# Limiting the weight transfers under way, and twelve small fillers ahead of TensorE's first work

## The diff under test

Each block's two weight matrices are laid side by side in memory and come in one transfer. Blocks 2 to 12 of the first MLP are issued only when the block two before has landed, so that at most two are under way. The load of v, issued ahead of block 1 before, is now issued ahead of block 8. Twelve float32 matmuls of 32 columns follow the three fillers of 384 columns, which puts 48 more instructions ahead of all others on TensorE.

```diff
-FILLING = (DM, DM, DM)
+FILLING = (DM, DM, DM) + (32,) * 12
...
+W_UNDER_WAY = 2
+V_BEFORE = 8
...
             def load_weights(which, f):
-                w_in, w_out = ((w_in1, w_out1), (w_in2, w_out2))[which]
-                to = raw(which, f)
-                sp.dma_start(to[:, 0:DM], w_in[f * 128:(f + 1) * 128, :]).then_inc(ld_w[which][f], 16)
-                sp.dma_start(to[:, DM:2 * DM], w_out[f * 128:(f + 1) * 128, :]).then_inc(ld_w[which][f], 16)
+                if which == 0 and W_UNDER_WAY <= f < W_EARLY:
+                    sp.wait_ge(ld_w[0][f - W_UNDER_WAY], 16)
+                sp.dma_start(raw(which, f), (w1, w2)[which][f * 128:(f + 1) * 128, :]).then_inc(ld_w[which][f], 16)
...
             for f in range(NF):
                 if f == 1:
                     sp.wait_ge(scored[0], 3)
+                if f == V_BEFORE:
                     load_v(0)
                 load_weights(0, f)
...
-                    act.wait_ge(ld_w[which][f], 32)
+                    act.wait_ge(ld_w[which][f], 16)
...
-        "w_in1": blocks(moe_w_in[order]),
-        "w_out1": np.ascontiguousarray(moe_w_out),
-        "w_in2": blocks(moe2_w_in),
-        "w_out2": np.ascontiguousarray(moe2_w_out),
+        "w1": np.concatenate([blocks(moe_w_in[order]), moe_w_out], axis=1),
+        "w2": np.concatenate([blocks(moe2_w_in), moe2_w_out], axis=1),
```

More of the change, by code:

```diff
@@ L177, in past, with attention_mlp @@
         eng.wait_ge(sem, value)
-def attention_mlp(nc, q, q_first, a_odd, k, v, alpha, w_in1, w_out1, w_in2, w_out2, alpha2, x1, out):
+def attention_mlp(nc, q, q_first, a_odd, k, v, alpha, w1, w2, alpha2, x1, out):
     with ExitStack() as ctx:
```

## What the kernel has to compute

```python
def _attn_ref(q, k, v, alpha):
    ...
    for t in range(S):
        state = alpha[:, :, t, :, None] * state + np.einsum('bhd,bhe->bhde', k[:, :, t], v[:, :, t])
        y[:, :, t] = np.einsum('bhd,bhde->bhe', q[:, :, t], state)
    return y

# x: attention output as 3072 tokens x 384
h = x @ w_in;  x = (h - np.tanh(h)) @ w_out                                  # first MLP
h = x @ w_in2; out = (np.maximum(h, 0) + alpha2 * np.minimum(h, 0)) @ w_out2 # second MLP
```

## Where the time went without the edit

| | |
|---|---|
| median of three runs | 927.85 us |
| the profiled execution | 928.46 us |
| its span | 926.8 us |
| granted TensorE clock, mean | 1.00 |
| busy: PE, DVE, ACT, POOL | 905.6, 564.3, 327.1, 210.4 us |
| instruction queue q8 | 69 packets, 1.13 MB |

### Its profile

One profiled execution on the slowest core, in us unless ns is written; L12 is line 12 of the kernel. 1 busy time (PEld: TensorE's weight loads), 2 busy tenths in 40 slices (PEclk: granted clock), 3 DMA queues, 4 the chain that ended last, 5 costly groups with the idle time before them and its releaser, 6 DMA issues.

```text
span 926.8 us, 22784 instructions
## 1 busy us (share of the span) xinstructions
PE 905.6 (98%) x9915; PEld 744.5 (80%) x9915; DVE 564.3 (61%) x724; ACT 327.1 (35%) x536; POOL 210.4 (23%) x193
## 2 busy tenths in 40 slices
PE   5799999999999999999999999999999999999998
PEld 4588788888888888888888888888888888888886
DVE  7888857655874676487344465555555555555553
ACT  6852634254244425433444521211211211212211
POOL 7654505332350434044214410000000000000000
PEclk9999999999999999999999999999999999999999
DMA  8542073034205312420072020100100100100000
GB/s 277 150 141 98 2 208 91 3 76 143 82 3 118 135 47 59 161 81 2 2 267 75 1 69 0 37 32 0 68 0 0 68 0 0 68 0 0 35 1 34
DMA packets 24965, 61.05 MB, mean 66 GB/s; under 512 B 3216, under 2 KB 11408, under 8 KB 22352
## 3 DMA queue, kind: packets, MB, share of 16 engines
q1 hardware_dynamic: 24672, 59.07, 20.3%
q10 hardware_dynamic: 208, 0.72, 0.3%
HBM read 46.15 MB, written 9.44 MB: 60 GB/s over the span
## 4 chain that ended last, share of the span: by engine, by line
PE 95%; issue 1%; DMA 1%; DVE 1%; POOL 1%; ACT 0%; POOLq 0%; DVEq 0%
PE ph L798 28%; PE ph L746 15%; PE acc L807 14%; PE acc L811 14%; PE acc L808 14%; PE ps L567 4%; PE ps L650 1%; DMA q_early<-q 1%; PE ps L561 1%; PE ps L554 1%; PE py L650 1%; POOL k_t L1354 1%; PE ph L650 1%; PE py L729 0%; PE ps L729 0%
## 5 line engine op out<-in xcount | busy, mean ns | idle before, releaser
L1015 ACT ACTIVATE g_hi<-g 128x512 fp32r<-128x512 f32 x192 | 121.2, 631 | 423.9 <-PE acc L811 335.7
L1274 DVE TENSOR_TENSOR g_lo<-g,g_hi 128x512 fp32r<-128x512 f32 x192 | 142.0, 740 | 193.9 <-ACT g_hi L1015 193.2
L807 PE MATMUL acc<-g_hi,w_lo 128*128 128x512 f32 x576 | 226.2, 393 | 0.0
L798 PE MATMUL ph<-x_hi,w_hi 128*128 128x512 f32 x576 | 224.5, 390 | 0.2 <-DVE x_lo L1128 0.2
L808 PE MATMUL acc<-g_hi,w_hi 128*128 128x512 f32 x576 | 224.3, 389 | 0.0
L798 PE MATMUL ph<-x_lo,w_hi 128*128 128x512 f32 x576 | 224.2, 389 | 0.0
L811 PE MATMUL acc<-g_lo,w_hi 128*128 128x512 f32 x576 | 224.2, 389 | 0.0
L746 PE MATMUL ph<-x_hi,w_lo 128*128 128x512 f32 (+1 forms) x579 | 165.6, 394 | 0.6 <-DVE w_lo L1249 0.5
L798 PEld LDWEIGHTS ph<-x_hi,w_hi 128*128 128x128 f32 x576 | 108.1, 188 | 23.3 <-DVE x_lo L1128 0.4
L807 PEld LDWEIGHTS acc<-g_hi,w_lo 128*128 128x128 f32 x576 | 108.1, 188 | 23.0
L811 PEld LDWEIGHTS acc<-g_lo,w_hi 128*128 128x128 f32 x576 | 108.1, 188 | 22.7
(11 more groups left out here) (154 smaller groups left out, 623.5 us busy)
## 6 DMA issues: line engine op xcount, KB each, us to landing
v_t<-v SPq DMA_DIRECT2D x6, 1024.0 KB, 5.8
a_t<-alpha SPq DMA_DIRECT2D x5, 1024.0 KB, 7.0
k_t<-k SPq DMA_DIRECT2D x5, 1024.0 KB, 5.2
x<-x_out SPq DMA_DIRECT2D x6, 768.0 KB, 7.5
x_in<-x SPq DMA_DIRECT2D x6, 768.0 KB, 4.8
kT<-trees SPq DMA_DIRECT2D x64, 64.0 KB, 2.0
q_w<-q SPq DMA_DIRECT2D x10, 384.0 KB, 5.5
out<-prob SPq DMA_DIRECT2D x5, 768.0 KB, 3.8
```

The costliest lines, as they stand in the source:

```text
L798: mm = pe.matmul(ph[:, f % 2, :], w_hi[:, f, kt * 128:(kt + 1) * 128], x[:, kt, :], start=False, stop=(x is x_lo and kt == KT - 1))
L807: pe.matmul(acc[:, m, :], w_lo[:, f, part], g_hi[:, f % 2, :], start=(f == 0), stop=False)
L1015: act.activation(g_hi[:, f % 2, :], g[:, f % 2, :], ACT.Copy).then_inc(g_hi_made, 1)
L1274: dve.tensor_tensor(g_lo[:, f % 2, :], g[:, f % 2, :], g_hi[:, f % 2, :].bitcast(F32), ALU.subtract).then_inc(g_lo_made, 1)
```

## Expected

TensorE, busy from about 46 us to the end, was taken to bound the kernel. Stops -1.5, Y group -0.5, filler +0.5 sum to -1.5 us, or 926.3 us, put at 926.2 for shorter stalls elsewhere; range 923.0 to 928.5 us.

## On the chip

Change in run time: +1.0%.

The changed kernel takes 938.12 us, the median of five runs (935.86 to 938.33), against 928.80 us of the kernel before in five runs on the same chip: a ratio of 1.010, 95% interval 1.0089 to 1.0111. It is 9.3 us slower.

The account below looks back on a forecast made before the run.

Parts of the forecast that it names:

- only the opening can move the end: Start, first attention tile passing between engines: TensorE is busy from about 46 us, so savings or costs here move the end one for one.
- shorter stalls elsewhere: Outside the opening: a small allowance that takes the forecast from 926.3 to 926.2 us.
- its way to a slower kernel: Filler passes cost 0.16 us each, first scores start 1.7 us late, shifted pages stall elsewhere: about 929.2 us.
- The filler's price: Filler before the first scores: 24 passes at 0.11 us take 2.6 us, starting scores about 0.5 us later.
- Late instruction fetches behind the weights: Opening: TensorE's stops of 1.00 us at 22.48 and 2.26 us at 33.23 are fetches queued behind transfers and should shrink.
- its 1.5 us: Opening, 2.26 us stop at 33.23: gain counted, as VectorE idles 1.56 us before 33.93 only for this stop.
- The gains counted in the opening: Opening: 1.5 us from the stops in groups of small matmuls and 0.5 us from the first Y group.
- The Y group of 1.93 us: First Y group, 1.93 us against 1.05 us later: the 0.9 us between looks like a late page, 0.5 us returns.

## Looking back

### Why the prediction was wrong

The forecast was 926.2 us, a gain of about 1.5 us, with 923.0 to 928.5 as its range; measured were 938.12 us, 9.3 us slower than before (928.80 us).

**Main cause: the new positions of the instruction pages.** The forecast held that, as TensorE is busy from 46 us to the end, only the opening can move the end. That step failed. It counted on shorter stalls elsewhere, worth 0.1 us, and named stalls from shifted pages only in its way to a slower kernel; behind the opening the profile shows 4.65 of its 7.4 us. TensorE's instructions come in packets of 16,384 bytes, and TensorE goes on 2.2 to 2.8 us after such a packet starts. If a page boundary falls into or close behind a run of small matmuls (10 to 30 ns each), that time is not covered. Before the change it was covered at every boundary between 110 and 440 us. With 48 instructions more, one boundary falls 12 matmuls ahead of the end of the second tile's Y products (the products of the scores with v), and TensorE stops for 1.83 us; by the matmuls around this stop the changed kernel falls back by 2.2 us. Smaller steps follow near 208, 238, 312 and 430 us.

Three runs bear this out. With the fillers alone added to the kernel before, the time was 934.48 us, 5.9 us more, with a stop of 1.81 us at the same matmul. With the change's transfers alone it was 929.11 us against 928.62, without that stop. With 256 instructions in front instead of 48, in narrow fillers (32 columns of weights instead of 128), the stop was gone, stops of the opening were back at the matmuls of the kernel before, and the kernel took 932.50 us (931.43 to 933.36) against 936.19 us (933.51 to 938.45) with 48 such instructions. In the profile, the loss behind the opening was 1.71 us instead of 4.58, so the positions are worth some 2.9 us there. The steps of 0.8 us near 312 and 430 us aren't there with the fillers alone, so the positions don't make them by themselves; what does, together with the moved transfers, no run shows.

The Trainium skill, "Advanced Engine Details and Errata", ISA Cache, gives a cache line of 16 KB, 256 instructions; the packets' size and the run with 256 instructions agree with it.

**The filler's price.** The forecast took 0.11 us a pass and a start later by 0.5 us. That price had no row behind it. The 24 passes took 4.96 us more (9.17 against 4.21), 0.21 us each, and the first scores started 2.78 us later: the term was too small by 2.3 us. 0.11 us is what a pass costs at the higher clock. With the fillers alone added to the kernel before, the clock record has 1.00 from 6.8 to 10.2 us, and the filler took 6.92 us: (6.92 - 4.21) / 24 = 0.11 us a pass. The third number from the end is the granted clock:

```profile
6.90:8.90 2.00, 2.00 (x21) 2.00 (x20) 0.24 (x2) 0.95 (x3) 0.80 (x4) 1.00 0.90 309
```

Even the forecast's way to a slower kernel, with 0.16 us a pass and about 929.2 us, was too cheap. The delay is not the cause by itself: with the same 48 instructions in fillers of 32 columns of weights the first scores started at 8.85 us, as before (8.79), and the kernel still took 936.19 us.

**Late instruction fetches behind the weights.** The forecast read the stops of 1.00 and 2.26 us in the opening as instruction fetches queued behind the transfers, which the limit of two under way would shorten. Fetches they are: a packet starts 2.71 and 2.39 us before TensorE goes on. The shortening came true for the small stops and gained nothing: with the transfers changed alone, the stop of 1.00 us was gone, its packet starting at 18.75 us instead of 19.77, but the time went into a wait for VectorE, and the next group started at 24.25 us instead of 24.30. For the large stop, on which the forecast built its 1.5 us, it failed: at 31 us it became 3.07 us long. The time from the packet's start to TensorE going on was 2.35 us there and 2.39 us before, but the packet started 0.72 us after TensorE had run out, and not 0.13 us ahead of it. In the changed kernel with narrow fillers it started 1.3 us after, at a DMA share of 0.97 to 0.98, and the stop was 3.80 us. So what load did here was to start a packet late, and only in one case did it go with a longer time behind the start (3.16 us). The limit did not empty the DMA engines at the right time: spreading the weights and issuing v at 26 us moved the load onto 30 to 32 us, a share of 0.99 where it had been 0.43.

**The gains counted in the opening.** The 2.26 us stop did vanish in the changed kernel, but neither part of the change does this alone: with the transfers alone it was 3.07 us, and with the fillers alone a stop of 2.03 us stood 23 matmuls ahead of its place. In the changed kernel the packet started at 28.57 us, with the DMA share at 0.61 from 28 to 30 us; with the fillers alone it started at 30.85 us, with 1.07. That fits a fetch behind transfers, and no run separates it. The lag behind the kernel before fell from 2.78 us at the first scores to 1.27 us at the following group (34.84 against 33.57 us). It was then lost again. A stop of 0.29 us came in at 38.21 us. And a Y group of 64 matmuls that took 2.07 us before took 3.17 us, over which the lag grew from 1.92 to 3.01 us. First before, then after:

```profile
41.67 2.07 PE L650 MATMUL ps<-prob,v_t 128*32 128x128 f32 x64
```

```profile
43.59 3.17 PE L653 MATMUL ps<-prob,v_t 128*32 128x128 f32 x64
```

**The Y group of 1.93 us.** The forecast took the 0.9 us by which the first Y group is longer than an equal later one for a late page and counted 0.5 us of gain. It is the clock. In the run with the transfers alone the group takes as long, and the granted clock has its records; the columns end with granted clock, DMA share and GB/s:

```profile
39.50 1.94 PE L653 MATMUL py<-prob,v_t 128*32 128x128 f32 x32
...
39.00:42.00 3.00, 3.00 (x75) 2.47 (x70) 2.12 (x4) 2.35 (x6) 2.19 (x3) 0.50 0.18 67
44.00:46.00 2.00, 1.97 (x56) 1.56 (x45) 1.97 (x4) 1.28 (x4) 1.11 (x1) 1.00 0.96 197
```

0.50 is the lower of the two levels, 1.2 GHz, and 1.00 is 2.4 GHz. The clock rose after the first dense matmuls of the Y products, at 42.5 us in that run. The traces of the kernel before and of the changed one show 1.00 in every window of the opening, but their first clock record comes at 42.0 and 46.1 us, and the same group takes 1.93 us in both ahead of it. With 256 instructions in front, the clock rises at 42.8 us, inside the group, which takes 1.33 us. The Trainium skill, "TensorE: Matmul & The Clock Gate", Part 1, has the array cold at 1.2 GHz until it has been busy; the trace agrees in the level. A later rise, at 46.1 us and not at 42.0, also fits the Y group of 64 matmuls that took 1.1 us longer.

**What stays open.** The fillers alone cost 5.9 us and the transfers alone nothing that can be measured, yet both together cost 9.3 us. Whether the two act on each other is not shown by the times: the ratio is 1.0051 to 1.0102 with the fillers alone and 1.0089 to 1.0111 with both, and these overlap. In the profiles, one execution each, the fillers alone cost 4.8 us and both 7.4 us. How the opening's 2.75 us splits into the late start, the stops and the clock is not settled either: with narrow fillers it is 3.42 us without a late start, with the 256 instructions 2.99 us.

### What to carry to other kernels

An instruction added ahead of a long unrolled program moves every page boundary behind it, so its cost isn't only its own time: count the stops of TensorE put down to "issue" over the whole span, and not only in the stretch that is edited. Here a boundary cost up to 2 us inside a run of small matmuls behind the opening, and up to 3.8 us in the opening with the DMA engines full; among long matmuls most cost nothing, but one just behind a run of 128 small ones cost 0.66 us. A shift has to be judged over all of them. Before a filler is priced, look up what its form costs at the clock of that moment: twelve small matmuls with weights of 128 columns took 5 us here, 2.7 us in an execution with the higher clock, and the same ones with weights of 32 columns 1.4 us.

### What the runs showed of the hardware that was not expected

- From the start of a 16 KB instruction packet to TensorE going on it took 2.2 to 2.8 us in the stops inside groups, at a DMA share of 1.06 (2.34 us, fillers alone, 22.66 us) as at 0.03 (2.29 us, changed kernel, 318.68 us). One took 3.16 us, with narrow fillers at 20.88 us; its packet alone took 1.82 us.
- A pass of a float32 matmul with 128 x 128 weights and 32 columns took 0.21 us in the opening ((9.17 - 4.21) / 24); with the fillers alone, at the higher clock, 0.11 us; with 32 columns of weights 0.06 us ((5.63 - 4.21) / 24), ahead of the first rise in the clock record, at 8.6 us.
- The clock's course in the opening differs between executions: with the fillers alone it was at 1.00 from 6.8 to 10.2 us and from 20.4 to 23.9 us before it rose for good at 44.3 us, which made the same filler 6.92 us long instead of 9.17.
